# Attention and two feed-forward layers in one kernel: four probability buffers, w_in matmuls first in a block, attention between the thirds of down

**Trace summary.** One profiled execution on the slowest core, in us unless ns is written; L12 is line 12 of the kernel. 1 busy time (PEld: TensorE's weight loads), 2 busy tenths in 40 slices (PEclk: granted clock), 3 DMA queues, 4 the chain that ended last, 5 costly groups with the idle time before them and its releaser, 6 DMA issues.

```text
span 505.6 us, 8440 instructions
## 1 busy us (share of the span) xinstructions
PE 455.4 (90%) x2738; PEld 354.7 (70%) x2739; DVE 364.7 (72%) x942; ACT 273.3 (54%) x702; POOL 268.5 (53%) x333
## 2 busy tenths in 40 slices
PE   6978679898989899999999999999999989399991
PEld 4545458786867677777777777867788878296670
DVE  2656567989888877989977879897877898402162
ACT  3446466766757767676667666566565645220010
POOL 5777356878867554455555545454755756310000
PEclk9579898999989999999999999999999999699997
DMA  6656402239411311111112102000060000502000
GB/s 190 183 164 197 144 23 91 68 94 291 128 53 39 113 52 52 50 51 50 52 52 88 50 26 72 1 2 0 2 229 1 1 0 0 188 21 84 22 21 23
DMA packets 29484, 37.51 MB, mean 74 GB/s; under 512 B 3456, under 2 KB 21888, under 8 KB 29440
## 3 DMA queue, kind: packets, MB, share of 16 engines
q1 hardware_dynamic: 28960, 35.39, 23.2%
q0 software_dynamic: 480, 1.57, 0.9%
HBM read 29.87 MB, written 7.08 MB: 73 GB/s over the span
## 4 chain that ended last, share of the span: by engine, by line
PE 53%; DVE 24%; POOL 9%; issue 6%; ACT 3%; DMA 3%; SPq 0%; POOLq 0%; DVEq 0%; ACTq 0%
PE sc_odd L645 21%; PE y L645 16%; PE sc_even L645 7%; DVE prob L1174 3%; PE turned L684 3%; PE turned L645 3%; DVE h_den L1192 3%; POOL w_lo L533 3%; DVE h_num L1202 2%; DVE h_num L1210 2%; DVE h_den L1195 2%; POOL h_den L551 2%; DVE prob L1158 2%; DVE h_num L1212 2%; DMA xg<-x_dram,idx_g 2%
## 5 line engine op out<-in xcount | busy, mean ns | idle before, releaser
L645 PE MATMUL sc_odd<-x_hi,w_hi 128*128 128x384 f32 x256 | 91.9, 359 | 0.0
L548 POOL TENSOR_SCALAR h_den<-h_inv,coef 128x384 f32<-128x384 f32 x64 | 54.0, 844 | 65.0 <-ACT h_inv L1016 64.6
L645 PE MATMUL sc_odd<-x_hi,w_lo 128*128 128x384 f32 x256 | 87.6, 342 | 0.0
L645 PE MATMUL sc_odd<-x_lo,w_hi 128*128 128x384 f32 x256 | 87.4, 341 | 0.0
L645 PE MATMUL y<-w_hi,g_hi 128*128 128x512 f32 x192 | 80.3, 418 | 0.9 <-POOL g_lo L556 0.8
L645 PE MATMUL y<-w_lo,g_hi 128*128 128x512 f32 x192 | 75.3, 392 | 0.0
L645 PE MATMUL y<-w_hi,g_lo 128*128 128x512 f32 x192 | 75.3, 392 | 0.0
L556 POOL TENSOR_TENSOR g_lo<-h_num,g_hi 128x384 fp32r<-128x384 f32 x64 | 65.8, 1029 | 14.4 <-ACT g_hi L1033 14.4
L551 POOL TENSOR_TENSOR h_den<-h_den,h_inv 128x384 f32<-128x384 f32 x64 | 70.3, 1099 | 5.3
L1006 ACT ACTIVATE h_inv<-h_den,coef 128x384 f32<-128x384 f32 x64 | 39.5, 617 | 47.5 <-POOL h_den L551 47.5
L1192 DVE SCALAR_TENSOR_TENSOR h_den<-h_den,coef,h_inv 128x384 f32<-128x384 f32 x64 | 52.1, 813 | 15.1 <-ACT h_inv L1008 14.7
(11 more groups left out here) (199 smaller groups left out, 830.6 us busy)
## 6 DMA issues: line engine op xcount, KB each, us to landing
qk<-ah SPq DMA_DIRECT2D x48, 178.0 KB, 2.7
stage<-wh SPq DMA_DIRECT2D x32, 256.0 KB, 2.7
vs<-ah SPq DMA_DIRECT2D x48, 128.0 KB, 2.9
result<-zeros SPq DMA_DIRECT2D x1, 3072.0 KB, 13.0
x_dram<-x2s SPq DMA_DIRECT2D x12, 256.0 KB, 2.4
w1s<-w SPq DMA_DIRECT2D x1, 2048.0 KB, 7.8
w2s<-w SPq DMA_DIRECT2D x1, 2048.0 KB, 8.4
qk<-ah SPq DMA_DIRECT2D x8, 112.0 KB, 2.4
```

The lines of the kernel that those rows point to most:

```text
L548: nc.gpsimd.tensor_scalar(h_den[:, s], u, coef[:, AB + 1:AB + 2], coef[:, AB:AB + 1], ALU.mult, ALU.add).then_inc(lin_ready, 1)
L645: return nc.tensor.matmul(dst, lhsT, rhs, start=start, stop=stop)
```

**Timings so far.**

- median of 3 runs: 507.99 us (507.71 to 510.8)
- profiled execution, its own time: 507.45 us
- its span in the trace: 505.6 us
- TensorE matmuls busy: 455.4 us (90%)
- VectorE busy: 364.7 us (72%)
- ScalarE busy: 273.3 us (54%)
- GpSimd busy: 268.5 us (53%)
- TensorE busy in 0 to 90 us: 73.15 of 90 us, granted clock 0.83
- TensorE busy in 90 to 180 us: 83.31 of 90 us, granted clock 0.98
- TensorE busy in 180 to 300 us: 119.36 of 120 us, granted clock 1.00

**Task.**

```python
# attention: 2 batches, 8 heads, 768 positions, head size 64, 4 sink keys and a window of 128
scores = scale * np.matmul(q, k.transpose(0, 1, 3, 2))
scores = np.where(keep, scores, -1000000000.0)
scores = scores - np.max(scores, axis=-1, keepdims=True)
a = np.exp(scores)
a = a / (np.sum(a, axis=-1, keepdims=True) + 1e-09)
x = np.matmul(a, v)                       # reshaped to 1536 x 512

# first layer: 512 -> 2048 -> 512, a rational function between
h = x @ w_in
P = a[0] + a[1] * h + a[2] * h2 + a[3] * h3
Q = 1.0 + np.abs(b[0]) * np.abs(h) + np.abs(b[1]) * h2
g = P / (Q + 1e-06)
x2 = g @ w_out

# second layer: 8 experts, each token goes to the one with the largest logit, scaled by its gate
```

**Modification.** The probability buffers and their statistics become four. GpSimd casts all sixteen w_in chunks to w_hi (before, VectorE cast the odd ones) and no longer makes row_eps; VectorE makes it, and normalizes each head by a per-row scalar. The routing constants are made in block 16. On TensorE a block opens with hidden, then come scores, transposes, the first third of down, values, the second third, the tail, and the last third. ScalarE and VectorE take the passes over hidden earlier in a block.

```diff
+PROBS = 4
...
-    prob, _, _ = place("prob", [P, 3, 2, KP], fp32)
+    prob, _, _ = place("prob", [P, PROBS, 2, KP], fp32)
...
         def weight_low(c):
             dst = slice(c * CHUNK, (c + 1) * CHUNK)
 
-            if c % 2:
-                pool.wait_ge(split_dve, c // 2 + 1)
-            elif c < FB:
-                pool.wait_ge(split_pool, c // 2 + 1)
+            if c < FB:
+                pool.wait_ge(split_pool, c + 1)
+            elif c % 2:
+                pool.wait_ge(split_dve, (c - FB) // 2 + 1)
             else:
...
-        def row_guard(s):
-            m = s % 3
-
-            pool.wait_ge(exp_ready, s + 1)
-            nc.gpsimd.tensor_scalar(row_eps[0:QT, m], row_sum[0:QT, m], 1e-9, 1.0, ALU.add, ALU.mult).then_inc(eps_ready, 1)
...
+        nc.gpsimd.memset(wg[:], 0.0).then_inc(wg_cleared, 1)
         for s in range(FIRST):
             if s in (1, 3):
                 mask(1 + s // 2)
-            if s % 2 == 0:
-                weight_high(s)
+            weight_high(s)
             weight_low(s)
-            row_guard(s)
-            if s == 6:
-                route_consts()
-        row_guard(FIRST)
         pool.wait_ge(coef_ready, 3)
 
         for i in range(NI):
-            if i in SCORE_OF:
-                row_guard(SCORE_OF[i])
             denominator(i)
             if i >= 1:
                 g_low(i - 1)
             if i < FB:
                 weight_low(FB + i)
+            if i == FB:
+                route_consts()
...
-        def down(i):
+        def down(i, j):
             g, f = divmod(i, FB)
-            pe.wait_ge(glo_ready, i + 1)
-            if i < FB:
-                pe.wait_ge(split_lo, FB + i + 1)
+            if j == 0:
+                pe.wait_ge(glo_ready, i + 1)
+                if i < FB:
+                    pe.wait_ge(split_lo, FB + i + 1)
+            if f == 0 and g > 0:
+
+                pe.wait_ge(x2_ready[j], g)
             w = slice((FB + f) * CHUNK, (FB + f + 1) * CHUNK)
-            for j in range(GTILES):
-                if f == 0 and g > 0:
-
-                    pe.wait_ge(x2_ready[j], g)
-                x = (slice(None), i % 2, slice(j * P, (j + 1) * P))
-                last = three(y_bank[j][:], (g_hi[x], g_lo[x]), (w_hi[:, w], w_lo[:, w]), f == 0, f == FB - 1)
-            last.then_inc(y_done, 1)
+            x = (slice(None), i % 2, slice(j * P, (j + 1) * P))
+            last = three(y_bank[j][:], (g_hi[x], g_lo[x]), (w_hi[:, w], w_lo[:, w]), f == 0, f == FB - 1)
+            if j == GTILES - 1:
+                last.then_inc(y_done, 1)
...
         for i in range(NI):
+            hidden(i)
             if i in SCORE_OF:
                 if tail_slot(i - 1):
                     tail_taken(*tail_slot(i - 1))
                 scores(SCORE_OF[i])
             if i in TURN_OF:
                 turn(TURN_OF[i])
-            hidden(i)
+            if i >= LAG:
+                down(i - LAG, 0)
             if i in TURN_OF:
                 values(TURN_OF[i])
+            if i >= LAG:
+                down(i - LAG, 1)
             if tail_slot(i):
                 if i in SCORE_OF:
 
                     scores_taken(pe, SCORE_OF[i])
                 tail(*tail_slot(i))
             if i >= LAG:
-                down(i - LAG)
+                down(i - LAG, 2)
...
         def exponent(s):
             act.wait_ge(max_ready, s + 1)
-            if s >= 3:
-
-                act.wait_ge(inv_ready, s - 2)
+            if s >= PROBS:
+
+                act.wait_ge(inv_ready, s - PROBS + 1)
...
             if i >= 1:
                 reciprocal(i - 1)
+            if tail_slot(i) and tail_slot(i)[1] == 0:
+                x2_out(tail_slot(i)[0])
+            magnitude(i)
+            numerator(i)
             if i in TURN_OF:
                 out_of_psum(TURN_OF[i])
-            if tail_slot(i) and tail_slot(i)[1] == 0:
-                x2_out(tail_slot(i)[0])
             if i in SCORE_OF:
                 exponent(SCORE_OF[i])
-            magnitude(i)
+            if i in TURN_OF:
+                x_high(TURN_OF[i])
+            if i >= 1:
+                g_high(i - 1)
             if tail_slot(i):
...
-            numerator(i)
-            if i in TURN_OF:
-                x_high(TURN_OF[i])
-            if i >= 1:
-                g_high(i - 1)
...
-            if s >= 3:
-
-                dve.wait_ge(pt_psum, s - 2)
+            if s >= PROBS:
+
+                dve.wait_ge(pt_psum, s - PROBS + 1)
...
         def row_inverse(s):
-            m = s % 3
+            m = s % PROBS
+            dve.wait_ge(exp_ready, s + 1)
+            v.tensor_scalar(row_eps[0:QT, m], row_sum[0:QT, m], 1e-9, None, ALU.add).then_inc(eps_ready, 1)
             dve.wait_ge(eps_ready, s + 1)
             v.reciprocal(row_inv[0:QT, m], row_eps[0:QT, m]).then_inc(inv_ready, 1)
 
         def normalize(s):
...
-            p = prob[0:QT, m, :, 0:n]
-            tt(p, p, row_inv[0:QT, m].unsqueeze(2).broadcast_to([QT, 2, n]), ALU.mult).then_inc(p_ready, 1)
+            for h in range(2):
+                last = v.tensor_scalar(prob[0:QT, m, h, 0:n], prob[0:QT, m, h, 0:n], row_inv[0:QT, m, h:h + 1], None, ALU.mult)
+            last.then_inc(p_ready, 1)
...
-            if s < FIRST and s % 2:
-                weight_high(s)
...
         for i in range(NI):
             if tail_slot(i) and tail_slot(i)[1] == 0:
                 x2_out(tail_slot(i)[0])
-            if i in SCORE_OF:
-                row_max(SCORE_OF[i])
             if i >= 1:
                 refine(i - 1)
                 quotient(i - 1)
             if i in SCORE_OF:
-                row_inverse(SCORE_OF[i])
-                normalize(SCORE_OF[i])
-            if tail_slot(i):
-                tail_out(*tail_slot(i))
+                row_max(SCORE_OF[i])
             numerator(i)
             if i < FB and i % 2:
                 weight_high(FB + i)
+            if i in SCORE_OF:
+                row_inverse(SCORE_OF[i])
+                normalize(SCORE_OF[i])
             if i in TURN_OF:
                 x_low(TURN_OF[i])
+            if tail_slot(i):
+                tail_out(*tail_slot(i))
```

More of the change, by code:

```diff
@@ L120, in program @@
     logits, _, _ = place("logits", [P, GTILES, E], fp32)
[L121 to L124, removed]
+    neg_max, _, _ = place("neg_max", [P, PROBS, 2], fp32)
+    row_sum, _, _ = place("row_sum", [P, PROBS, 2], fp32)
+    row_eps, _, _ = place("row_eps", [P, PROBS, 2], fp32)
+    row_inv, _, _ = place("row_inv", [P, PROBS, 2], fp32)
     W8, _, _ = place("W8", [P, GTILES, E], fp32)
@@ L264, in program @@
     fold_made = sem("fold_made")
+    wg_cleared = sem("wg_cleared")
     stage_in = [sem(f"stage_in{i}") for i in range(STAGES)]
@@ L427, in _ @@
             if i == 5:
-                sp.wait_ge(r_consts, 1)
+                sp.wait_ge(wg_cleared, 1)
                 sp.dma_start(wg[:, :, 0:E], w_gate.rearrange("(k p) e -> p k e", p=P)).then_inc(wg_in, 16)
@@ L513, in route_consts @@
             link(nc.gpsimd.affine_select(before[:], ones[:], [[1, P]], ALU.is_gt, 0.0, base=0, channel_multiplier=-1))
-            link(nc.gpsimd.memset(wg[:], 0.0))
             link(nc.gpsimd.memset(carry[:], 0.0))
@@ L683, in turn @@
                     c = slice(k * P, (k + 1) * P) if w == KC - P else slice(k * P, k * P + w)
-                    last = nc.tensor.transpose(dst[0:c.stop - c.start, j * QT:(j + 1) * QT], prob[0:QT, s % 3, h, c],
+                    last = nc.tensor.transpose(dst[0:c.stop - c.start, j * QT:(j + 1) * QT], prob[0:QT, s % PROBS, h, c],
                                                ident[0:QT, 0:QT])
@@ L903, in _ @@
             expert_hidden(0, 0, 1)
-        down(NI - 2)
-        down(NI - 1)
+        for j in range(GTILES):
+            down(NI - 2, j)
+        for j in range(GTILES):
+            down(NI - 1, j)
         pe.wait_ge(num2_ready, NI)
@@ L959, in exponent @@
             act.wait_ge(max_ready, s + 1)
-            if s >= 3:
-                act.wait_ge(inv_ready, s - 2)
+            if s >= PROBS:
+                act.wait_ge(inv_ready, s - PROBS + 1)
             n = keys(s)
             for h in range(2):
-                last = nc.scalar.activation(prob[0:QT, s % 3, h, 0:n], prob[0:QT, s % 3, h, 0:n], ACT.Exp,
-                                            bias=neg_max[0:QT, s % 3, h:h + 1], scale=-1.0,
-                                            accum_out=row_sum[0:QT, s % 3, h:h + 1])
+                last = nc.scalar.activation(prob[0:QT, s % PROBS, h, 0:n], prob[0:QT, s % PROBS, h, 0:n], ACT.Exp,
+                                            bias=neg_max[0:QT, s % PROBS, h:h + 1], scale=-1.0,
+                                            accum_out=row_sum[0:QT, s % PROBS, h:h + 1])
             last.then_inc(exp_ready, 1)
@@ L1131, in _ @@
         v.memset(zeros[:], 0.0).then_inc(zeros_made, 1)
-        for m in range(3):
+        for m in range(PROBS):
             v.memset(prob[:, m, :, KC:KP], 0.0)
@@ L1151, in row_max @@
```

(12 more changed lines are left out.)

**Outcome.** Slower: a run takes 3.2% more time than it did.

| | before | after |
|---|---|---|
| median | 509.06 us, 4 runs (507.71 to 510.8) | 524.55 us, 4 runs (523.89 to 525.99) |
| after / before | | 1.0316, 95% interval 1.0287 to 1.0345 |
| span of the profiled execution | 505.6 us | 524.2 us |
| VectorE busy, instructions | 364.7 us, 942 | 415.8 us, 1047 |
| first block in the chain of waits | 62.1 us | 55.9 us |

The kernel became slower by 3.2%. From these marks the opening became 6.2 us shorter. The groups became longer by 10.0, 9.5, 3.4 and 1.5 us: the first is 176.0 - 55.9 = 120.1 us against 172.2 - 62.1 = 110.1. The loss is in the blocks, and mostly in the first two groups.

What follows compares the result with a forecast made beforehand. The prediction took attention's chain of step pairs to bound the opening and TensorE the blocks. It summed 508 - 11 (opening) - 5 (x_lo) + 4 (prob_t copy) = 496 us, range 485 to 505.

Steps and rivals of the forecast that it cites:

- In the blocks TensorE is the limit: In the blocks: TensorE limits the time and its waits are short; no size of its own in the sum.
- sentence on a slower end: prob_t copy exposed in full at every block, 21 us, and VectorE's new order holding back the opening gain: about 518 us.
- The opening's term: Before the blocks: w_lo and row_eps leave each pair's chain, 5.7 us falling to 4.0 to 4.5; some 11 us saved.
- leaving these at nothing: Block 16: making the routing constants there delays one block by a little, charged at nothing.
- The gain on x_lo: TensorE's transposes: w_in matmuls ahead of them give x_lo time; about 5 us back of 13.0 us waiting.
- The price of the prob_t copy: In the blocks: 0.53 us copy covered only by a third of down, ScalarE taking hidden first; 0.1 us in 40 blocks, 4 us.

**Why the prediction was wrong.**

The main cause of the slower time is the new place of the softmax's inverse and normalization in VectorE's order: behind the numerator (two VectorE instructions on hidden) and the w_hi cast of the block. With only the row maximum moved back ahead of the refinement, the changed kernel took 527.5 us; with the inverse and the normalization also moved back ahead of the numerator it took 508.4 us. That one place is worth 19 us, more than the whole loss of 524.55 - 509.06 = 15.5 us.

Two things are seen to happen there, and no run parts them wholly. The normalization comes later by the numerator's two instructions (about 1.1 us) and, in every second of the first sixteen blocks, by the cast (0.4 to 1.2 us). And it meets GpSimd's g_lo and w_lo: the two tensor_scalar take 2.47 us at 115 us in the changed kernel, where they take 0.60 us right after the quotient, with GpSimd idle. TensorE's next transposes wait for them up to 3.0 us at a time, and VectorE, which still has x_lo to do for the same bank, is busy 58.18 of the 60 us from 90 to 150 us.

The Trainium skill, page "SBUF — State Buffer", section "Who interferes with whom", says that a VectorE instruction in a two-port mode, which tensor_scalar can enter, and a GpSimd instruction hold one pair of ports exclusively, whichever issues first, and that the other fully blocks. The traces agree with the block: beside g_lo and w_lo the pair of normalizations took 2.47 us and ended 0.15 us after w_lo, and ahead of g_lo it took 0.60 us while g_lo took 1.19 us rather than 1.01. Which of two issued first they do not settle: the record of the stretched pair starts 0.04 us ahead of g_lo's (115.42 and 115.46 us).

Point by point:

- "In the blocks TensorE is the limit" is the step that failed. It holds for the kernel before, where TensorE was busy 119.36 of 120 us from 180 to 300 us, and it was carried over to the kernel after without pricing VectorE's new order. VectorE was at 54.16 of 60 us from 90 to 150 us already before, so there was little room. In the changed kernel the chain of waits from 86 to 180 us has no piece of TensorE, and the four groups of blocks are 24.4 us longer. The sum had no term for it.
- The prediction's sentence on a slower end did name VectorE's new order, but as a loss of the opening's gain, not as a loss in the blocks, beside a prob_t copy exposed for 21 us. That its terms come near the measured time is chance: 508 - 5 + 21 = 524 us without the opening's gain (the text says 518), while TensorE waited only 4.6 us for the copy.
- The two tensor_scalar had no price either. In the kernel before, that edit alone cost 6 us (514.24 us, ratio 1.0125). In the changed kernel, putting the one tensor_tensor back brought 8.3 us (516.28 us). Of this the opening had 5.7 and 4.2 us, by the start of the first block.
- The opening's term, 11 us from taking the weight split and row_eps out of each pair of steps, was right for those parts. With one tensor_tensor and the old order in the blocks a pair took 4.4 us (predicted 4.0 to 4.5) and the first block started 10.1 us earlier; in the changed kernel it started 6.2 us earlier. What the fourth buffer gave of it was not run by itself. With these parts alone the kernel took 501.72 us (ratio 0.9866): of the 10.1 us gained ahead of the blocks, 6.8 us (1.34% of before) are left at the end. In its trace the first group of blocks is 3.8 us longer than before (113.9 against 110.1 us), the others within 0.4 us; the reason was not followed. The second group, which holds the routing constants of block 16, took 100.0 us there against 99.7, so leaving these at nothing did no harm.
- The gain on x_lo, 5 us, is seen in the waits: those of TensorE for it fell from 13.0 us to 6.3 us at the transposes and 2.2 us at hidden. No run shows what it is worth in time.
- The price of the prob_t copy, 4 us, was of the right size, but not spread over 40 blocks: TensorE waited for it ten times, 4.6 us in all. The new orders of TensorE and ScalarE together cost 3.3 us (509.26 us with VectorE's order alone put back, 505.92 us with all three).

A sum with the measured terms reads: 6.2 us gained in the opening, some 24.4 us lost in the four groups of blocks (10.0 + 9.5 + 3.4 + 1.5), together 18.2 us; the spans differ by 18.6 us. The place of the normalization explains the first of these groups, which took 109 us with it and the row maximum put back and 120 us with the row maximum alone. It does not explain the second, which stayed at 111.1 us; that 9.5 us is open.

A second reading fell as well. In the trace of the changed kernel ScalarE's longest wait, 25.2 us between 60 and 170 us, is for the row maximum, which had also moved back. Putting it first again cut that wait to 1.0 us and left the kernel at 527.5 us. The wait was real, but the time did not hang on it.

How much of the 19 us is the later place and how much the longer instruction is not parted, but one number speaks for the place: with the row maximum alone put back the 112 normalizations took 50.8 us in all rather than 77.2, and VectorE was busy 94.75 rather than 105.19 of the 110 us from 60 to 170 us, with no gain in time. A kernel with the late place and an undisturbed normalization was not tried.

**What to carry to other kernels.**

When a change reorders the work of several engines, price each engine's new order by itself: for every instruction that releases the limiting engine, ask what now stands in front of it and what the neighbouring engine runs at that moment. An instruction that is fast where nothing disturbs it (0.60 us for the pair of tensor_scalar) can be several times slower at another place in the same program (2.47 us). And a long wait in the trace is a suspect, not a cause: here ScalarE's longest one went away with no gain.

**What the hardware showed unexpectedly.**

The same instruction on tiles of the same shape took from 0.34 us to 1.38 us by what ran around it: the 112 normalizations took 77.2 us in the changed kernel (730 ns each), 54.1 us with the old order on all three engines (524 ns), 50.8 us with the row maximum alone put back (495 ns), and 40.9 us with the row maximum and the normalization put back (409 ns).

An instruction on 112x2 elements is stretched as well. The timeline of the changed kernel in the opening:

```profile
45.21 1.28 POOL L534 TENSOR_TENSOR w_lo<-stage,w_hi 128x512 fp32r<-128x512 f32 x1
...
45.25 1.27 DVE L1164 TENSOR_SCALAR row_eps<-row_sum 112x2 f32<-112x2 f32 x1
```

row_eps starts 0.04 us after w_lo and ends with it, at 46.5 us; from 190 to 250 us, with other neighbours, it took 0.17 us. So moving this two-element sum from GpSimd to VectorE took it out of GpSimd's queue but not away from GpSimd's weight split.
